# Output step of a chunked recurrence: even and odd heads in row halves and banks of their own

### What is the reference?

```python
y[:, :, t] = einsum('bhd,bhde->bhe', rt, state)
Sa = einsum('bhde,bhe->bhd', state, at)
state = state * wt[:, :, None, :] - einsum('bhd,bhe->bhde', Sa, bt) + einsum('bhd,bhe->bhde', vt, kt)
# then, on 3072 tokens of 320 features
x = relu(x @ w_in) ** 2 @ w_out                 # hidden size 2048
out = sum(p[:, e] * (relu(x @ w1[e]) @ w2[e]))  # 4 experts, hidden size 1024
```

### Which lines change?

In `output` TensorE multiplies the state of the even heads with rows 0 to 39 alone and that of the odd heads with rows 64 to 103 alone, where it used all 104 rows for both. The even and the odd y go to two banks, and so do the turned states: the step takes four banks where it took two. The second product (with `GM`) keeps all 128 rows, and goes to the two y banks. VectorE multiplies y by the decays in two instructions, one for each bank. Semaphores and the waits of the other engines follow.

```diff
--- before.py
+++ after.py
@@ -194,6 +194,7 @@
         attended = sem("attended")
         gm_ready = sem("gm_ready")
         y_done = sem("y_done")
+        y_first = sem("y_first")
         y_ready = sem("y_ready")
         y_stored = sem("store_y")
         st_turned = sem("st_turned")
@@ -711,32 +712,36 @@
 
             def output(j, c):
                 k, sd, st = chunk(j, c), SD[j % 2], ST[j % 2]
-                i = take(banks_a)
+                y1, y2 = take(banks_a), take(banks_a)
                 if c:
                     pe.wait_ge(sd_ready, 2 * k)
                 elif j >= 2:
                     pe.wait_ge(sd_ready, 2 * (k - 2))
                 pe.wait_ge(gm_ready, 2 * k + 2)
                 for to, x, q in HEADS:
-                    for par, rows in enumerate((slice(0, C), slice(C, ROWS))):
-                        pe.matmul(bank[i][rows, to * C:(to + 1) * C],
-                                  sd[:, to, par * D:par * D + rows.stop - rows.start], RV[j % 2][:, x, 0, q, c, :],
-                                  start=to == 0, stop=False, skip_group_check=True)
+                    for par, (i, lo, end) in enumerate(((y1, 0, C), (y2, C, ROWS))):
+                        pe.matmul(bank[i][lo:end, to * C:(to + 1) * C], sd[lo:lo + D, to, par * D:par * D + end - lo],
+                                  RV[j % 2][lo:lo + D, x, 0, q, c, :], start=to == 0, stop=False,
+                                  skip_group_check=True)
                 for to, x, q in HEADS:
-                    for par, rows in enumerate((slice(0, C), slice(C, ROWS))):
-                        t = pe.matmul(bank[i][rows, to * C:(to + 1) * C],
-                                      keys_of(j, x, c, par, q, rows.stop - rows.start), GM[:, par, to, :],
+                    for par, (i, lo, end) in enumerate(((y1, 0, C), (y2, C, ROWS))):
+                        t = pe.matmul(bank[i][lo:end, to * C:(to + 1) * C],
+                                      keys_of(j, x, c, par, q, end - lo), GM[:, par, to, :],
                                       start=False, stop=to == 2 * NP - 1, skip_group_check=True)
                 t.then_inc(y_done, 1)
-                banks_a.free[i] = y_ready, k + 1
-                i = take(banks_a)
+                banks_a.free[y1] = y_first, k + 1
+                banks_a.free[y2] = y_ready, k + 1
+                i1, i2 = take(banks_a), take(banks_a)
                 pe.wait_ge(state_new, k + 1)
                 for to, x, q in HEADS:
-                    for par, lo in enumerate((0, C)):
-                        t = pe.matmul(bank[i][lo:lo + D, to * D:(to + 1) * D], st[:, x, q, :],
-                                      ident[0:ROWS, lo:lo + D], start=True, stop=True)
-                t.then_inc(st_turned, 1)
-                banks_a.free[i] = sd_ready, 2 * k + 2
+                    cols = slice(to * D, (to + 1) * D)
+                    even = pe.matmul(bank[i1][0:D, cols], st[0:D, x, q, :], ident[0:D, 0:D], start=True, stop=True)
+                    odd = pe.matmul(bank[i2][C:ROWS, cols], st[C:ROWS, x, q, :], ident[C:ROWS, C:ROWS], start=True,
+                                    stop=True)
+                even.then_inc(st_turned, 1)
+                odd.then_inc(st_turned, 1)
+                banks_a.free[i1] = sd_ready, 2 * k + 1
+                banks_a.free[i2] = sd_ready, 2 * k + 2
 
             def up_bank(i, u, uf, f, hi, lo, tail, cols):
 
@@ -897,9 +902,9 @@
                                   st[:, :, :, :].rearrange(flat), ALU.add).then_inc(ts_ready, 1)
                 dve.wait_ge(ts_ready, k + 1)
                 if c:
-                    dve.wait_ge(st_turned, k)
+                    dve.wait_ge(st_turned, 2 * k)
                 elif j >= 2:
-                    dve.wait_ge(st_turned, k - 2)
+                    dve.wait_ge(st_turned, 2 * (k - 2))
                 dve.tensor_tensor(st[:, :, :, :], TS[:, :, :, :],
                                   CT[j % 3][:, :, :, c, C:C + 1].broadcast_to([ROWS, 2, NP, D]),
                                   ALU.mult).then_inc(state_new, 1)
@@ -921,8 +926,11 @@
                 dve.wait_ge(y_done, k + 1)
                 if k:
                     dve.wait_ge(y_stored, 32 * k)
-                dve.tensor_tensor(YT[:, :, :, :].rearrange("p q x t -> p x q t"), bank[i][0:ROWS, :].rearrange("p (x q t) -> p x q t", x=2, t=C),
-                                  CT[j % 3][:, :, :, c, 0:C], ALU.mult).then_inc(y_ready, 1)
+                for i, rows, signal in ((i, slice(0, C), y_first), (banks_a.take(), slice(C, ROWS), y_ready)):
+                    dve.tensor_tensor(YT[rows, :, :, :].rearrange("p q x t -> p x q t"),
+                                      bank[i][rows, :].rearrange("p (x q t) -> p x q t", x=2, t=C),
+                                      CT[j % 3][rows, :, :, c, 0:C], ALU.mult).then_inc(signal, 1)
+                banks_a.take()
                 banks_a.take()
 
             def split_up(g):
@@ -1145,12 +1153,13 @@
             def output(j, c):
                 k = chunk(j, c)
                 banks_a.take()
-                i = banks_a.take()
-                act.wait_ge(st_turned, k + 1)
+                banks_a.take()
+                i1, i2 = banks_a.take(), banks_a.take()
+                act.wait_ge(st_turned, 2 * k + 2)
                 act.wait_ge(y_done, k + 1)
                 if k < 4:
                     act.wait_ge(states_zero, 4)
-                for par, lo in enumerate((0, C)):
+                for par, (i, lo) in enumerate(((i1, 0), (i2, C))):
                     act.activation(SD[j % 2][lo:lo + D, :, par * D:(par + 1) * D],
                                    bank[i][lo:lo + D, 0:2 * NP * D].rearrange("p (h e) -> p h e", e=D),
                                    ACT.Copy).then_inc(sd_ready, 1)
@@ -1328,6 +1337,7 @@
             def load_decays(j, x):
                 b = 2 * (j % 2) + x
                 if j >= 3 and x == 0:
+                    sp.wait_ge(y_first, chunk(j - 3, 1) + 1)
                     sp.wait_ge(y_ready, chunk(j - 3, 1) + 1)
                 sp.dma_start(CT[j % 3][:, x, :, :, :].rearrange("p q c t -> p (q c t)"),
                              w[j // 2, b]).then_inc(w_loaded[2 * (j % 3) + x], 16)
@@ -1403,6 +1413,7 @@
 
             def store_y(j, c):
                 k = chunk(j, c)
+                sp.wait_ge(y_first, k + 1)
                 sp.wait_ge(y_ready, k + 1)
                 feats = x_dram[j // 2].rearrange("(q a e) (c b t) -> a c e q b t", a=2, e=D, b=NB, c=2)
                 for par, lo in enumerate((0, C)):
```

### What does the profiler show before the change?

How to read it: one execution, slowest core, us unless ns; L and a number is a source line. 1 busy time by engine, 2 the same in 40 slices (tenths; PEclk the granted TensorE clock), 3 DMA queues, 4 the chain that set the end, 5 groups by cost and what they waited for, 6 DMA issues and landing times.

```text
span 1529.9 us, 37351 instructions
## 1 busy us (share of the span) xinstructions
PE 1393.9 (91%) x16320; PEld 1199.3 (78%) x16320; DVE 778.5 (51%) x1137; ACT 486.7 (32%) x861; POOL 410.0 (27%) x787
## 2 busy tenths in 40 slices
PE   3177769999899989999989999999999999999999
PEld 2177657777777777777767899899899999899898
DVE  7836637677576686654566533333333333333333
ACT  1032334544445454455555312121111212121111
POOL 0516248446455474560020201010010101010000
PEclk9997689989989999999999999999999999999999
DMA  5544653945736657453454301001010101000012
GB/s 143 133 92 115 152 116 92 205 105 150 174 105 179 137 137 185 98 150 78 135 161 123 100 32 38 1 1 38 1 39 0 39 1 38 1 1 1 1 48 56
DMA packets 169349, 130.04 MB, mean 85 GB/s; under 512 B 118884, under 2 KB 141924, under 8 KB 168164
## 3 DMA queue, kind: packets, MB, share of 16 engines
q1 hardware_dynamic: 137380, 92.93, 24.5%
q10 hardware_dynamic: 31808, 34.74, 8.5%
HBM read 107.19 MB, written 20.45 MB: 83 GB/s over the span
## 4 chain that ended last, share of the span: by engine, by line
PE 69%; DVE 12%; DMA 6%; issue 4%; POOL 4%; ACT 2%; SPq 2%; DVEq 0%; ACTq 0%; POOLq 0%
PE bank L750 30%; PE bank L758 21%; PE bank L790 5%; DVE CI L856 2%; POOL LU L1294 2%; POOL PROD L1292 2%; PE bank L794 2%; PE bank L582 1%; DVE KBT L867 1%; DMA LN<-blocks_scratch 1%; DVE CT L847 1%; PE bank L722 1%; PE bank L569 1%; DMA XZ<-turned_scratch 1%; PE bank L687 1%
## 5 line engine op out<-in xcount | busy, mean ns | idle before, releaser
L758 PE MATMUL bank<-UC,HH 128*128 128x320 f32 x1536 | 345.6, 309 | 0.2 <-DVE X L1040 0.2
L1248 ACT ACTIVATE HH<-bank 128x512 fp32r<-128x512 f32 x192 | 114.4, 598 | 524.7 <-PE bank L750 524.7
L750 PE MATMUL bank<-XC_hi,UC 128*128 128x512 f32 x768 | 270.4, 392 | 0.9 <-DVE HL L1065 0.9
L1065 DVE SCALAR_TENSOR_TENSOR HL<-bank,HH 128x512 fp32r<-128x512 f32 x192 | 132.1, 691 | 253.9 <-ACT HH L1248 253.8
L758 PEld LDWEIGHTS bank<-UC,HH 128*128 128x128 f32 x1536 | 258.6, 188 | 2.6 <-DVE X L1040 0.7
L758 PE MATMUL bank<-UC,HL 128*128 128x320 f32 x768 | 236.9, 308 | 0.0
L1312 POOL TENSOR_TENSOR UC<-RAWC,UC 128x352 fp32r<-128x352 f32 x64 | 62.6, 1015 | 637.0 <-ACT UC L1216 637.0
L1044 DVE SCALAR_TENSOR_TENSOR X<-bank,P,X 128x320 f32<-128x320 f32 x168 | 92.5, 551 | 171.5 <-PE bank L758 171.5
L750 PEld LDWEIGHTS bank<-XC_hi,UC 128*128 128x128 f32 x768 | 144.1, 188 | 32.2 <-DVE HL L1065 1.1
L1294 POOL TENSOR_TENSOR LU<-LU,PROD 128x30 f32<-128x30 f32 (+4 forms) x330 | 160.2, 486 | 25.9
L1292 POOL TENSOR_TENSOR PROD<-LN,LU 128x30 f32<-128x30 f32 (+4 forms) x330 | 155.2, 470 | 25.9
(11 more groups left out here) (112 smaller groups left out, 2594.9 us busy)
## 6 DMA issues: line engine op xcount, KB each, us to landing
U1R<-in_wb ACTq DMA_DIRECT2D x46, 384.0 KB, 3.5
U2R<-in_wb ACTq DMA_DIRECT2D x46, 320.0 KB, 3.6
RAWC<-in_wc SPq DMA_DIRECT2D x8, 1408.0 KB, 6.4
KBT<-in_kb SPq DMA_DIRECT2D x24, 416.0 KB
RV<-in_rv SPq DMA_DIRECT2D x12, 832.0 KB
VU<-in_vn SPq DMA_DIRECT2D x12, 640.0 KB
LN<-blocks_scratch SPq DMA_DIRECT2D x24, 256.0 KB, 5.8
CT<-in_w SPq DMA_DIRECT2D x24, 211.2 KB
```

What stands on the lines that cost most here:

```text
L750: t = pe.matmul(bank[i][:, :], lhs, rhs, start=n == 0, stop=n == len(pairs) - 1)
L758: t = pe.matmul(bank[i][:, 0:DM], g[:, f, cols], wt, start=f == 0 and n == 0, stop=f == n_f - 1 and n == 2)
L1065: dve.scalar_tensor_tensor(out=HL[step % 2][:, f, :], in0=bank[i][:, :], scalar=0.0, in1=HH[step % 2][:, f, :].bitcast(F32), op0=ALU.max, ...
L1248: act.activation(HH[step % 2][:, f, :], bank[i][:, :], ACT.Relu).then_inc(hh_c, 1)
```

### What were the times without the change?

| | |
|---|---|
| time, median of 3 runs | 1530.18 us (1527.09 to 1531.66) |
| the profiled execution | 1531.71 us, span 1529.9 us |
| TensorE busy | 1393.9 us (91%) |
| VectorE busy | 778.5 us (51%) |
| ScalarE busy | 486.7 us (32%) |
| mean granted TensorE clock | 0.964 of full speed |

### Faster or slower?

The edit cost 0.98% of the run time.

| | before | changed |
|---|---|---|
| time, median of 4 runs | 1530.36 us (1527.09 to 1531.66) | 1544.92 us (1539.99 to 1549.66) |
| the profiled execution | 1531.71 us, span 1529.9 us | 1539.99 us, span 1538.2 us |
| VectorE busy | 778.5 us | 797.9 us |

The ratio is 1.0098, with a 95% interval of 1.0059 to 1.0137: the kernel became 1% slower, 14.6 us by the medians. The changed kernel scatters more than the one before, and its profiled execution is the fastest of its four, so the trace shows 8.3 us of the loss and not all of it. One execution in all that follows, of the kernel with only the turned states in row halves, took 2253.06 us at a granted clock of 0.572 and is left out of that kernel's median and ratio.

The account below looks back on a forecast made before the run. TensorE was taken as the bound, VectorE work counting only where TensorE is about to wait. 1530.2 + 2.5 (shape gaps) + 3 + 1 (VectorE) = 1536.7 us, less slack 1535 us, range 1528 to 1543.

Parts of the forecast that it names:

- both mechanisms: Output step: TensorE gaps where the tile shape changes, +2.5 us, and VectorE's extra multiply instruction, +3 us and +1 us.
- Row halves bring no gain, since the two column halves already run side by side: TensorE's first y product: an even/odd pair already takes 0.058 us, against 0.06 us in opposite halves, so no gain.
- Two gaps a step are at most 5 us, and half is likelier: +2.5 us: TensorE in 24 output steps: two shape changes of about 0.1 us each, at most 5 us, likelier +2.5 us.
- Some 0.3 us of VectorE's 0.65 us come out as a wait in ten stages: +3 us, and +1 us in the opening: After even-chunk outputs, the extra multiply makes TensorE wait, +3 us; the opening's four outputs, chained on VectorE, add 1 us.
- The second pair of banks was freed before: Output step: it takes four banks, but those taken second were already free, so no cost was added.
- the 1 us of the opening: The opening's four outputs, where VectorE is the chain: the extra instruction adds about 1 us.
- Some slack gives back a little: Whole kernel: slack lowers the summed 1536.7 us to 1535 us.
- The strongest way to the other side, pairs 0.02 us quicker: First product and transposes: separate banks and 40 rows save 15 us, ending about 1520 us; chance of faster 0.17.

### Why was the prediction right or wrong?

The forecast was slower, 1535 us with a range of 1528 to 1543 us; measured was 1544.92 us, ratio 1.0098. The direction and both mechanisms held. The gaps at the changes of tile shape were sized too small, at 2.5 us in place of some 6 us, and the time fell just outside the range.

The main cause: TensorE loses about 0.15 us each time it changes between row halves and all rows, and the new output step has two such changes where it had none. That made the step 2.89 us instead of 2.62 us, and undoing the row halves alone, with the new banks and the split multiply kept, took 7.5 us off (ratio 1.0042 instead of 1.0091 on the same chip; uncertain by some 6 us, and part of it may be a granted clock that was lower by 0.0037 in the changed kernel). With sixteen changes a step instead of two, at the same instructions, the kernel took 1593.76 us. Over the stretch of two output steps in which TensorE hardly waits and the clock is full, the row halves cost 50.58 instead of 50.09 us, 5.9 us for all 24 steps by an estimate. The second cause: VectorE's extra instruction delays the key scaling that TensorE waits for; the split of the multiply alone, without the row halves and banks, cost 5.5 us (ratio 1.0036, interval 1.0018 to 1.0055). The banks make 0.9 us by the ratios, which is not told from zero. Together 5.5 + 0.9 + 7.5 = 13.9 us; the kernels follow one on the other, so this sum closes by itself and confirms nothing.

Point by point:

- "Row halves bring no gain, since the two column halves already run side by side": right. The first product in row halves took 1.14 us where it had taken 1.15 us. The turned states became 0.03 to 0.05 us a step quicker, which I had not forecast.
- "Two gaps a step are at most 5 us, and half is likelier: +2.5 us": this step failed. The gap was taken as 0.1 us from a row that goes from full matmuls to the output step, and halved without a row to stand on. The trace shows 0.15 us at the first change and 0.17 us at the second, 0.27 us a step after the gain of 0.05 us is taken off, and 24 x 0.27 = 6.5 us. The times gave 7.5 us; that the two come so close is in part luck, as the 7.5 us are uncertain by some 6 us. This would also be the reading of the Trainium skill's page "TensorEngine Tiling (Array Packing)", section "Key Properties": "Changing tiling mode (not just tile) drains the TensorE". The trace agrees, with 0.15 us for a change between 64-row and 128-row tiles and nothing for the change from 104*64 to 128*64, which have the same row tiling.
- "Some 0.3 us of VectorE's 0.65 us come out as a wait in ten stages: +3 us, and +1 us in the opening": right place, roughly the right size. The scaling stands right behind the even output in eight stages (2 to 9), not ten. With the split alone the stretch from output to key transposes grew by 0.84 us a stage over six stages, as the spare time of 0.3 us that one step showed was not there in the stages in which TensorE already waited for the scaling. In the changed kernel's two traces the same stretch grew by 0.6 and by 0.2 us a stage. In the two last stages, which have no key scaling ahead, the fillers kept their 1.98 us. The split alone cost 5.5 us in all, with an interval of 2.8 to 8.4 us that holds the 4 us of the forecast. No run shows the 1 us of the opening: the first output step of stage 2 started at 182.4 us before, at 178.8 us with the split alone and at 183.3 and 182.0 us in the changed kernel.
- "The second pair of banks was freed before": right as far as the runs can tell; the kernel with the new banks and the split multiply, but all rows, stands 0.06 points of ratio, 0.9 us, over the split alone.
- "Some slack gives back a little": no run shows it for the full change. The sum of 1536.7 us was taken down to 1535 us for it. With only the turned states in row halves the total time did not rise (ratio 0.9994, interval 0.9975 to 1.0012) where 3 us were to be expected; the wait for the key scaling behind the output steps shrank by only 0.3 us, so the rest stays open. Where TensorE hardly waits, that kernel took 50.33 us over two output steps against 50.13 us before.
- "The strongest way to the other side, pairs 0.02 us quicker": did not happen; a pair keeps 0.058 us in either layout.

What stays open: the wait for the split input of the feed-forward layer was 16.1 and 16.4 us in the changed kernel's two traces and 11.6 us before, 11.3 us with all rows and 12.0 us with the split alone. But it also was 14.5 us in the kernel in which the second half of the split multiply stands behind the key scaling, which is hardly slower than before, so no cause is claimed for it. Open as well is why the changed kernel ran at a lower mean granted clock (0.9645 against 0.9685 in the kernel before on the same chip), which by the runs of the kernel before (0.7 us for 0.001) is worth some 3 us of its loss.

### What carries over to other kernels?

Look at the tile shapes of neighbouring steps, not at one matmul: going to row halves for one product while the next needs all rows costs a gap at each border (0.15 us here), and it brings nothing where column halves already keep two matmuls going at once (1.14 us against 1.15 us). Splitting one VectorE instruction by partitions doubled its time here (0.68 to 1.40 us), and what this costs is read at the next instruction behind it that another engine waits for; moving the second half behind that instruction took the added wait away (15.3 us instead of 20.5 us over six stages, with 15.5 us before). When a trace has a row with a gap like the one that a change will add, use its full size, and read the slack of a wait from all stages instead of one. When the waits of one kernel scatter by as much as the effect, look for a stretch in which nothing waits: over 50 us of it, the four kernels without the gaps agree here within 0.05 us.

### What did the runs show that was not expected?

- A change between 64-row and 128-row tiles costs 0.14 to 0.17 us of TensorE at the full granted clock, in both directions; from all rows to row halves and back it came out as 0.14 us over 28 changes. A change from 104*64 to 128*64 costs nothing visible (0.93 us from the first to the second product, of which the matmuls themselves fill 0.92 us).
- Turned states worked from 40 rows instead of 104: 0.03 to 0.05 us less for 32 records.
- 16 changes a step at unchanged work moved the kernel by 52 us, in gaps too small to show as rows in the list of waits; they are found by the starts of neighbouring groups in the timeline.
